# Peeling the last expert chunk around the first MLP turns, and another order for the first step and the block ends

### What is the reference?

```
attn = banded attention with sinks (2 x 8 heads, 768 x 64)      # -> 1536 tokens x 512
x    = tokens; for those with x @ w_skip > 0:                   # top-1 of 8 experts
       x += gate * (relu(x @ w1[e]) @ w2[e])                    # 512 -> 1024 -> 512
h    = x @ w_in                                                 # 512 -> 2048
out  = where(h > 0, h, exp(min(h, 0)) - 1) @ w_out              # 2048 -> 512
```

### What was edited?

On ScalarE, VectorE and TensorE the last chunk of the last expert is taken out of the loop; its index is computed once by VectorE as `final_i`. In that chunk TensorE turns the three remaining tiles of the first block's rows between the two halves of the down product, ScalarE splits them right after its second `h_hi`, and VectorE makes their low parts ahead of the chunk's `y`. The split of `w_in`'s second quarter moves behind them, and its load waits for the rows' gather. The terms of step 0 are split ahead of the steps, and step 0 has an order of its own on ScalarE and VectorE. At a block's end ScalarE now copies P7 and then P1 out of PSUM; VectorE sums P4 in the middle of the step that follows, then P2, P6 and P5, and finishes with two additions within SBUF and P3 in the step after. The last block ends in four VectorE steps in place of six, with one ScalarE copy and two GpSimd additions. Tiles that must now live longer are declared elsewhere.

```diff
@@ -657,6 +664,15 @@
...
+        def final_of(eng, first, chunk):
+            eng.wait_ge(final_named, 1)
+            final = eng.value_load(final_i[0:1, 0:1], min_val=E - 1, max_val=CHUNKS - 1)
+            with eng.If(first < final):
+                with eng.Fori(first, final) as g:
+                    chunk(g)
+            return final
         def in_acts(second):
@@ -670,10 +686,10 @@
...
                     (in_pair if j == NP else out_pair)(p)
-            elif e == E - 1 and j in (0, NP):
+            elif e == E - 1 and j == 0:
                 for p in (2, 3):
-                    (in_pair if j == NP else out_pair)(p)
+                    out_pair(p)
@@ -785,11 +801,11 @@
...
+            sp.wait_ge(gathered[TB - 1], 16)
             sp.wait_ge(down_done, base_of(sp, E - 1) + 1)
...
-            sp.wait_ge(gathered[TB - 1], 16)
             sp.wait_ge(up_done, base_of(sp, E) * 2)
@@ -797,8 +813,8 @@
...
             out_tiles = out.rearrange("(t p) d -> p t d", p=P)
-            for event, count, first, cols in ((last_step, 3, 2, right), (last_pooled, 1, 0, right), (last_pooled, 2, 2, left),
-                                              (last_step, 6, 0, left)):
+            for event, count, first, cols in ((last_pooled, 1, 0, right), (last_step, 3, 0, left), (last_pooled, 2, 2, right),
+                                              (last_step, 4, 2, left)):
                 sp.wait_ge(event, count)
@@ -953,12 +972,13 @@
...
             pool.wait_ge(p_one_kept, NB)
-            for i in range(TB):
+            for i in range(2):
                 pool.wait_ge(out_stored[i], 16 * (NB - 1))
-            pool.wait_ge(sides_kept, 1)
+            pool.wait_ge(side_kept, 1)
             pool.tensor_tensor(row_sb[:, 0:2, right], p_one[:], side_two, ALU.add).then_inc(last_pooled, 1)
-            pool.wait_ge(last_step, 4)
-            pool.tensor_tensor(row_sb[:, 2:4, left], u_three[:], sum_two, ALU.add).then_inc(last_pooled, 1)
+            pool.wait_ge(out_step, 5 * (NB - 1) + 1)
+            pool.wait_ge(last_step, 1)
+            pool.tensor_tensor(row_sb[:, 2:4, right], row_sb[:, 2:4, right], sum_one, ALU.add).then_inc(last_pooled, 1)
@@ -1073,13 +1093,21 @@
...
                     hook(i)
-                turn_in(g + 1)
-                hook(2)
-                hook(3)
+                if not last:
+                    turn_in(g + 1)
+                    hook(2)
+                    hook(3)
+            def first_rows(i, end):
+                if i:
+                    act.wait_ge(x2_turned, i)
+                else:
+                    act.wait_ge(xg_turned, end + 1)
+                act.activation(x_hi[:, :, i * P:(i + 1) * P], ps_x2[i][:], ACT.Copy).then_inc(x2_hi_done, 1)
...
             turn_in(0)
-            for e in range(E):
+            for e in range(E - 1):
                 lo, hi = bases
@@ -1087,15 +1115,15 @@
...
                         chunk(g, lambda j: None)
-                if e + 2 < E1:
-                    bases = [hi, base_of(act, e + 2)]
+                bases = [hi, base_of(act, e + 2)]
             end = bases[1]
-            def first_rows(i):
-                if i:
-                    act.wait_ge(x2_turned, i)
-                act.activation(x_hi[:, :, i * P:(i + 1) * P], ps_x2[i][:], ACT.Copy).then_inc(x2_hi_done, 1)
+            final = final_of(act, bases[0], lambda g: chunk(g, lambda j: None))
+            chunk(final, lambda j: split_in_expert(E - 1, j, None, None, lambda p: in_hi_pair(act, p),
+                                                   lambda p: out_hi_pair(act, p)), last=True)
+            for i in range(TB):
+                first_rows(i, end)
+            for p in (2, 3):
+                in_hi_pair(act, p)
@@ -1143,11 +1171,13 @@
...
-            def keep_p_one(tb):
-                act.wait_ge(early_done, (tb + 1) * FP)
+            def keep_first_two(tb):
+                act.wait_ge(first_summed, tb + 1)
                 if tb:
-                    act.wait_ge(out_step, 7 * tb)
+                    act.wait_ge(out_step, 5 * tb)
+                    act.wait_ge(joined, 2 * tb)
+                act.activation(u_three[:], ps_sum[P7][:], ACT.Copy).then_inc(p_seven_kept, 1)
                 act.activation(p_one[:], ps_sum[P1][:], ACT.Copy).then_inc(p_one_kept, 1)
@@ -1165,14 +1195,21 @@
...
                 exponential(s, 0)
-                if s and deferred(s - 1):
+                if s == 0:
+                    clear(s, 1)
+                    high(s, 0)
+                    exponential(s, 1)
+                    high(s, 1)
+                    return
+                if deferred(s - 1):
                     high(s - 1, 2)
-                    high_terms(s - 1, 1)
-                if not after_start(s):
-                    high(s, 0)
+                    if s > 1:
+                        high_terms(s - 1, 1)
+                if starts_block(s):
+                    keep_first_two(tb - 1)
+                high(s, 0)
                 high_terms(s, 0)
-                if starts_block(s):
-                    keep_p_one(tb - 1)
                 if s in LATE:
@@ -1180,8 +1217,6 @@
...
                 exponential(s, 1)
-                if after_start(s):
-                    high(s, 0)
                 if turns_beside(s) is not None:
@@ -1194,20 +1229,15 @@
...
-            def keep_sides():
-                for n, (side, product) in enumerate(((side_two, P2), (side_six, P6))):
-                    act.wait_ge(block_summed, 3 * (NB - 1) + n + 1)
-                    act.activation(side, ps_sum[product][:], ACT.Copy).then_inc(sides_kept, 1)
-            for i in range(TB):
-                first_rows(i)
+            high_terms(0, 0)
+            high_terms(0, 1)
             act.wait_ge(y_copied, end + 1)
...
                 superstep(s)
-            keep_p_one(NB - 1)
-            keep_sides()
+            keep_first_two(NB - 1)
+            act.wait_ge(block_summed, 3 * (NB - 1) + 1)
+            act.activation(side_two, ps_sum[P2][:], ACT.Copy).then_inc(side_kept, 1)
@@ -1563,7 +1595,18 @@
...
             place_tokens()
-            for e in range(E):
+            def first_rows():
+                for i in range(TB):
+                    dve.wait_ge(x2_hi_done, i + 1)
+                    dve.tensor_tensor(x_lo[:, :, i * P:(i + 1) * P], ps_x2[i][:], x_hi[:, :, i * P:(i + 1) * P],
+                                      ALU.subtract).then_inc(x2_lo_done, 1)
+            def beside_last(j):
+                split_in_expert(E - 1, j, None, None, lambda p: in_lo_pair(dve, p), lambda p: out_lo_pair(dve, p))
+                if j == NP:
+                    first_rows()
+            for e in range(E - 1):
                 lo, hi = bases
@@ -1571,17 +1614,14 @@
...
                         chunk(g, lambda j: None)
-                if e + 2 < E1:
-                    bases = [hi, base_of(dve, e + 2)]
+                bases = [hi, base_of(dve, e + 2)]
                 if e == 0:
                     keep_lists(base_of(dve, E))
-            def first_rows():
-                for i in range(TB):
-                    dve.wait_ge(x2_hi_done, i + 1)
-                    dve.tensor_tensor(x_lo[:, :, i * P:(i + 1) * P], ps_x2[i][:], x_hi[:, :, i * P:(i + 1) * P],
-                                      ALU.subtract).then_inc(x2_lo_done, 1)
+            final = final_of(dve, bases[0], lambda g: chunk(g, lambda j: None))
+            chunk(final, beside_last)
+            for p in (2, 3):
+                in_lo_pair(dve, p)
@@ -1623,57 +1663,65 @@
...
-            def joined(tb, step, to, a, product, summed):
-                if product == P3:
-                    dve.wait_ge(late_done, (tb + 1) * FP)
-                elif summed:
-                    dve.wait_ge(block_summed, 3 * tb + summed)
-                if step > 1:
-                    dve.wait_ge(out_step, 7 * tb + step - 1)
+            def join(tb, step, to, a, product):
+                if step > 2:
+                    dve.wait_ge(out_step, 5 * tb + step - 1)
                 dve.tensor_tensor(to, a, ps_sum[product][:], ALU.add).then_inc(out_step, 1)
+            def sum_four(tb):
+                dve.wait_ge(p_seven_kept, tb + 1)
+                dve.wait_ge(early_done, (tb + 1) * FP)
+                if tb:
+                    dve.wait_ge(out_stored[2], 16 * tb)
+                    dve.wait_ge(out_stored[3], 16 * tb)
+                join(tb, 1, row_sb[:, 2:4, right], u_three[:], P4)
...
                 dve.wait_ge(p_one_kept, tb + 1)
+                dve.wait_ge(block_summed, 3 * tb + 1)
                 if tb:
...
                     dve.wait_ge(out_stored[1], 16 * tb)
-                joined(tb, 1, row_sb[:, 0:2, right], p_one[:], P2, 1)
+                join(tb, 2, row_sb[:, 0:2, right], p_one[:], P2)
             def u_two(tb):
-                joined(tb, 2, p_one[:], p_one[:], P6, 2)
-            def u_three_sum(tb):
-                joined(tb, 3, u_three[:], p_one[:], P7, 0)
```

(151 more changed lines are left out.)

### What did one profiled run look like?

How to read it: one execution, slowest core, us unless ns; L and a number is a source line. 1 busy time by engine, 2 the same in 40 slices (tenths; PEclk the granted TensorE clock), 3 DMA queues, 4 the chain that set the end, 5 groups by cost and what they waited for, 6 DMA issues and landing times.

```text
span 516.0 us, 9941 instructions
## 1 busy us (share of the span) xinstructions
PE 499.5 (97%) x3540; PEld 427.3 (83%) x3541; DVE 352.9 (68%) x832; ACT 308.2 (60%) x647; POOL 87.5 (17%) x139
## 2 busy tenths in 40 slices
PE   8999999999999999999999999999999999999995
PEld 3777777757999999998788888988988988989894
DVE  6788888858551555586577888686666578666656
ACT  4788777712341444475666776765666665656663
POOL 7000000002111111139602222007000001200001
PEclk9999999999999999999999999999999999999998
DMA  8399788731695699999610000004000000200002
GB/s 219 103 327 324 261 287 276 280 124 42 231 340 206 192 370 350 386 352 352 205 36 1 0 2 1 1 1 144 20 1 2 0 2 0 83 1 1 1 1 81
DMA packets 41268, 72.33 MB, mean 140 GB/s; under 512 B 4036, under 2 KB 11460, under 8 KB 41220
## 3 DMA queue, kind: packets, MB, share of 16 engines
q1 hardware_dynamic: 36402, 61.61, 34.7%
q0 software_dynamic: 2320, 7.60, 4.6%
q10 hardware_dynamic: 2498, 2.51, 1.4%
HBM read 57.56 MB, written 14.16 MB: 139 GB/s over the span
## 4 chain that ended last, share of the span: by engine, by line
PE 81%; DVE 8%; ACT 6%; issue 3%; DMA 1%; DVEq 0%; POOLq 0%; POOL 0%; ACTq 0%
PE ps_sum L2090 17%; PE ps_h L2001 12%; PE ps_y L1745 10%; PE ps_g L2071 7%; PE ps_g L2072 7%; PE ps_g L2078 7%; PE ps_qk L1766 4%; PE ps_turn L1796 4%; PE ps_pv L1828 4%; PE ps_pv L1809 2%; DVE acts L1613 1%; PE ps_pv L1842 1%; ACT acts L1116 1%; ACT below_zero L1120 1%; DVE acts L1598 1%
## 5 line engine op out<-in xcount | busy, mean ns | idle before, releaser
L1135 ACT ACTIVATE a_hi<-acts 128x512 fp32r<-128x512 f32 (+1 forms) x72 | 50.0, 702 | 54.2 <-DVE acts L1604 32.3
L2071 PE MATMUL ps_g<-x_hi,in_hi 128*128 128x512 f32 x184 | 73.3, 399 | 2.0 <-ACT x_hi L1098 0.9
L2072 PE MATMUL ps_g<-x_hi,in_lo 128*128 128x512 f32 x184 | 72.5, 394 | 0.0
L1617 DVE TENSOR_TENSOR a_lo<-acts,a_hi 128x512 fp32r<-128x512 f32 (+1 forms) x72 | 57.6, 802 | 20.1 <-ACT a_hi L1135 19.4
L1598 DVE SCALAR_TENSOR_TENSOR acts<-below_zero,acts 128x512 f32<-128x512 f32 x48 | 34.1, 711 | 51.0 <-ACT below_zero L1120 50.8
L2001 PEld LDWEIGHTS ps_h<-xg_t,up_w 128*128 128x128 f32 x576 | 65.6, 192 | 0.9 <-ACT xg_t L1059 0.2
L2001 PE MATMUL ps_h<-xg_t,up_w 128*128 128x128 f32 x576 | 65.9, 275 | 0.0
L977 ACT ACTIVATE prob<-prob,low 128x288 f32<-128x288 f32 (+1 forms) x96 | 48.2, 504 | 19.9 <-DVE low L1265 19.8
L2090 PE MATMUL ps_sum<-t_hi,a_hi 128*128 128x256 f32 x192 | 54.7, 285 | 3.5 <-DVE a_lo L1617 1.8
L2090 PE MATMUL ps_sum<-t_hi,a_lo 128*128 128x256 f32 x192 | 54.1, 282 | 0.0
L2090 PE MATMUL ps_sum<-t_lo,a_hi 128*128 128x256 f32 x192 | 54.1, 282 | 0.0
(11 more groups left out here) (231 smaller groups left out, 1094.2 us busy)
## 6 DMA issues: line engine op xcount, KB each, us to landing
raw<-in_moe_w SPq DMA_DIRECT2D x16, 1024.0 KB, 7.0
up_w<-in_moe_w SPq DMA_DIRECT2D x16, 1024.0 KB, 9.8
in_raw<-in_moe_w_in SPq DMA_DIRECT2D x4, 1024.0 KB, 9.0
out_t<-in_moe_w_out SPq DMA_DIRECT2D x4, 1024.0 KB, 10.7
rows<-zeros SPq DMA_DIRECT2D x2, 1792.0 KB, 11.5
v_pair<-in_v SPq DMA_DIRECT2D x8, 384.0 KB, 5.9
rows<-x_tok SPq DMA_DIRECT2D x6, 512.0 KB, 7.1
k_pair<-in_k SPq DMA_DIRECT2D x7, 432.0 KB, 4.6
```

The costliest lines, as they stand in the source:

```text
L1135: act.activation(a_hi[:, TO[part], :], acts[:, FROM[part], :], ACT.Copy).then_inc(a_hi_done[part], 1)
L1617: dve.tensor_tensor(a_lo[:, TO[part], :], acts[:, FROM[part], :], a_hi[:, TO[part], :], ALU.subtract).then_inc(a_lo_done[part], 1)
L2071: pe.matmul(to, high[:, c, :], x_hi[:, c, :], start=(c == 0), stop=False)
L2072: pe.matmul(to, low[:, c, :], x_hi[:, c, :], start=False, stop=False)
```

### How long did it take before?

| | |
|---|---|
| median of 3 runs | 517.78 us (517.71 to 519.55) |
| the profiled execution's own time | 517.8 us |
| its span in the profile | 516.0 us, granted TensorE clock 0.997 |
| PE (TensorE matmul) busy | 499.5 us, 97% |
| PEld (TensorE weight load) busy | 427.3 us, 83% |
| DVE (VectorE) busy | 352.9 us, 68% |
| ACT (ScalarE) busy | 308.2 us, 60% |
| POOL (GpSimd) busy | 87.5 us, 17% |
| chain that ended last, by engine | PE 81%, DVE 8%, ACT 6%, issue 3%, DMA 1% |

### Did it help?

Faster: a run takes 0.96% less time than it did.

The changed kernel takes 513.74 us (median of 4 runs, 512.82 to 514.03), the kernel before beside it 518.54 us (517.71 to 519.55). The ratio is 0.9904, with a 95% interval of 0.9877 to 0.9930: 1.0% faster, or 5.0 us by the ratio (3.6 to 6.4). The profiled executions took 513.86 and 517.8 us; their spans, 512.0 and 516.0 us, differ by 4.0 us.

The account below looks back on a forecast made before the run. TensorE, busy 499.5 of 516.0 us, was taken as the bound, with only its gaps and the tail to win: 0.9 + 0.8 + 1.3 + 0.9 = 3.9 us, giving 513.9 us, range 512.6 to 516.5.

Parts of the forecast that it names:

- The case feared most: Late w_in load or rows turned mid down product stop TensorE about 6 us, giving about 520.5 us; slower had chance 0.07.
- Block ends: At the two block ends, TensorE's waits of 0.6 and 0.3 us each, 1.8 us together, were to shrink by 1.3 us.
- Step 0: In the first step after the last chunk, the first products' 1.2 us wait for activations' low parts: 0.8 us saved.
- The late load of `w_in`: Load now starts behind the gather; ScalarE's wait for its data, already 1.4 us, then sits in front of the first clear.
- Seam: Where the last chunk's down product meets the first `up`: TensorE's 0.9 us wait for split rows goes whole.
- Tail: Behind TensorE's last matmul, one of two dependent VectorE additions (0.70 and 1.07 us) goes: 0.9 us saved.
- The 0.6 us wait for `a_lo` in the last step: TensorE's wait in the last step, 0.6 us, was forecast to stay.

Follow-up runs that it names:

- the seam part alone: The kernel before with only the changed kernel's last chunk, split terms, w_in split and load, and orders of steps 0 and 1: 516.69 us beside 517.98.
- the block ends alone: The kernel before with only the new draining of banks at block ends and the new last rows: 515.18 us beside 517.98.

### Why was the prediction right, and where its terms were not?

The time was forecast at 513.9 us and came at 513.74. The mechanism was right: only TensorE's gaps and the tail were to be won, and they were. Of the four terms of the sum one was half of what was found and one had the wrong sign; their errors cancelled, and that the time came within 0.2 us is luck. The saving itself, 3.9 us forecast, is 4.0 us between the two profiled spans and 5.0 us (3.6 to 6.4) by the ratio of the runs. The case feared most, TensorE stopped for about 6 us by late rows or loads, did not come; 6 us on top of 513.9 is 519.9 us by the forecast's own numbers, not its 520.5.

**The main cause: at a block end the PSUM banks now come free in the order in which TensorE wants them.** TensorE starts a new block with P1, P7, P4. Before, VectorE joined P2 and P6 first and reached P7 and P4 third and fourth, so TensorE waited 0.3 us for P7's bank and 0.6 us for P4's at each of two block ends. Now ScalarE copies P7 out and VectorE joins P4 some 5 us before the new block's first product, and both waits are gone. It is worth 1.33 and 1.34 us, 2.67 us of the 4.0 us between the two profiled spans. With the block ends and the new last rows alone the kernel took 515.18 us beside 517.98. With the changed kernel's join of P4 alone moved behind those of P2, P6 and P5 it took 515.03 us in place of 513.74, and TensorE waited 0.56 us for that very bank again, which cost 0.78 us at each block end. That shows P4's share; P7's, the remaining 0.55 us of 1.33, was not tried by itself.

**Block ends, forecast 1.3 us for both, found 2.67.** This term failed in two ways. It took the rows' idle time, 1.8 us, as the most to be had, but a wait costs more than its row shows. Over a block end the distance between two `up`s was 6.65 us and is 5.32 us, a difference of 1.33 us for idle rows of 0.9 us; in the run with P4 joined last, 0.78 us were lost for a wait of 0.56 us. The difference is about 0.23 us for each wait: TensorE's rows overlap, matmuls starting every 0.12 us being drawn 0.28 us long, so the idle row begins 0.16 us late, and the second matmul after the wait starts 0.19 us after the first in place of 0.12. Two such waits of 0.3 and 0.6 us give 1.35 us. And the term took off 0.5 us for ScalarE's extra copy ahead of the high parts, of which the trace shows nothing: the block ends have no wait at all.

**Step 0, forecast 0.8 us saved, found 0.4 us lost** (between 0.6 us lost and 0.1 us won in five profiled runs with the same first steps). The step that failed was to credit what the new order takes out of VectorE's queue without counting what it puts in. Between the last `y` and the first activations VectorE now does two `in_lo` and two `t_lo`, 244.35 to 250.5 us without a gap; ScalarE had the exponential ready at 248.5 us, and the second clear had to wait 2.8 us for those activations. So the first P1 waits 1.4 us. GpSimd's subtractions beside it stretch this queue by an amount that differs from run to run: where they ended at 248.8 or 248.9 us and not at 250.0, the two `t_lo` took 1.82 us and not 2.37, and the wait was 0.9 or 1.0 us. That was not in the sum either. The late load of `w_in`, which the prediction feared and which the chain of waits of the changed kernel names, is not the cause: with the loads issued as before the data came 1.5 us sooner and the wait was 1.6 us, the time 513.77 us. With the two `in_lo` moved behind step 0 the 1.4 us wait went, but the time, 513.44 us, is not told apart from the changed kernel's: waits of 0.5 and 0.6 us came in the steps behind, and up to step 3 the trace was 0.4 us shorter than the changed kernel's and no shorter than two others that had `in_lo` in its place.

**Seam, forecast 0.9 us, found 1.03.** This term was right. The turns and splits fit beside the down product's second half, and TensorE goes from the last down matmul to the first `up` without a gap.

**Tail, forecast 0.9 us, found 0.6.** VectorE's last addition ends 1.1 us sooner after the last `up`s than before: one addition of 0.70 us fewer, and the last one takes 0.69 us in place of 1.07. But the time from it to the end grew from 2.85 to 3.4 us: four stores of 256 KB now leave within 2.0 us of each other and not 2.7, the last is issued 0.2 us behind the addition because the third's issue is still running, and it lands 2.8 us after its issue and not 2.4. With one store left out the time was 2.7 us. What a store costs the one behind it was not in the sum. The 0.6 us wait for `a_lo` in the last step stayed, as forecast.

**Not in the sum at all: 0.46 us between steps 2 and 4**, most of it where TensorE waited 0.5 us for ScalarE's second clear and waits 0.2 us now. It appears with the seam part alone and not with the block ends alone. Which move of the seam part brings it was not tried. Together with the 1.37 us that the block ends gave beyond the forecast it covered the 1.5 us that step 0 and the tail fell short; another 0.3 us had been lost ahead of the change.

The sum took its terms as independent, and the runs do not speak against it: the seam and first steps alone took 516.69 us beside 517.98 (0.8 to 1.8 us saved), the block ends and last rows alone 515.18 us (2.1 to 3.8 us saved), and the savings add up to 4.1 us by the medians.

### What carries over to other kernels?

Where accumulators are drained beside the next block's work, list the order in which the next block writes its banks and drain in that order; a copy by an engine with room, which frees a bank without waiting for the other sums, can be part of that even if it adds work. Price a TensorE wait by the distance between two milestones of the same work, not by its idle row. And when a low-priority job is put ahead of a chain on an engine that runs in order, count the whole queue up to the first instruction that the chain needs: the chain of waits may name the load at its head, and issuing that load sooner changes nothing if another entry of the queue starts later. Before a difference of some tenths of a microsecond between two traces is read as a gain, look how much traces of the same code differ over the same stretch.

### What did the runs show of the hardware?

- A subtraction of VectorE with both inputs in SBUF slows down beside GpSimd's, one with an input in PSUM does not. While GpSimd ran its sixteen `out_t` subtractions (to 250.0 us), two `t_lo` of the changed kernel took 1,222 ns each where the next one, alone, took 684 ns, and the two `in_lo` 3.26 us where one takes 1.22 us alone (in the run that has them behind step 0); `x_lo`, from PSUM and SBUF, took a mean of 682 ns in the same stretch. At the end of the kernel before, the last addition took 1.07 us beside GpSimd, and 0.69 us in the changed kernel, where GpSimd ends 0.13 us after it starts. The Trainium skill, "SBUF — State Buffer", section "SBUF: two separate sides", has a port pair that VectorE instructions with two SBUF inputs and GpSimd instructions take from each other for whole instructions; by that rule, the trace agrees on which forms suffer.
- A wait of TensorE of 0.56 us cost 0.78 us (P4's join last), and waits of 0.3 and 0.6 us together 1.33 us (before), at mean granted clocks of 0.998 and 0.997. Matmuls of 256 columns started 0.12 us apart while their rows were 0.28 us long, and the second one after a wait started 0.19 us after the first.
- Four stores of 256 KB issued within 2.0 us landed up to 2.8 us after issue, three within 1.8 us in 2.2 us, and the last of four spread over 2.7 us in 2.4 us.
